# A gated linear-attention kernel: attention weights and level products laid out with the head as the innermost index

### What is the reference?

```python
for t in range(S):
    ar, ai = a_re_n[:, :, t, :, None], a_im_n[:, :, t, :, None]      # |a| clipped to 0.999
    kv = np.einsum('bhd,bhe->bhde', k[:, :, t], v[:, :, t])
    S_re, S_im = ar * S_re - ai * S_im + kv, ar * S_im + ai * S_re
    y[:, :, t] = np.einsum('bhd,bhde->bhe', q[:, :, t], S_re)
# x = y as (3072 tokens, 384), then
x = (silu(norm(x) @ w_gate) * (norm(x) @ w_val)) @ w_out             # first network, 1536 wide
out = np.maximum(np.maximum(x @ w1, x @ w2), x @ w3) @ w_out2        # second network, 768 wide
```

### What was edited?

A was laid out as head, then position; it is now position, then head. The products of a level in PSUM get the same order. So the masked copy runs over eight heads in its innermost dimension, with the mask broadcast along it. TensorE now writes the columns of a head's products to PSUM with a step of eight elements (32 bytes), and reads a head's columns of A with the same step. ScalarE writes the diagonal of a head with that step, and its copy of the last level's products is contiguous on both sides. Amounts of data, instructions and waits stay as they were.

```diff
--- before.py
+++ after.py
@@ -161,7 +161,7 @@
         V, R = (row(n).rearrange("p (t h d) -> p t h d", t=TPU, h=H) for n in (8, 9))
         QP, KP = (row(n, 2).rearrange("p (t h d) -> p t h d", t=TPU, h=H) for n in (10, 12))
         KS = row(14).rearrange("p (h d) -> p h d", h=H)
-        A = row(15, 2)[:, 0:H * P].rearrange("p (h t) -> p h t", h=H)
+        A = row(15, 2)[:, 0:H * P].rearrange("p (t h) -> p t h", h=H)
 
         QK_T, RT = sb("QK_T", [D2, 2, H, P]), sb("RT", [D2, H, P])
         QT, KT = QK_T[:, 0], QK_T[:, 1]
@@ -441,11 +441,11 @@
                     wait(act, y_ready, g)
                     act.wait_ge(pol_v, V_ALL * u + V_DIAG)
                     for h in range(H):
-                        nc.scalar.activation(A[:, h, 0:BAND], eye_band[:], ACT.Copy,
+                        nc.scalar.activation(A[:, 0:BAND, h], eye_band[:], ACT.Copy,
                                              scale=DG[:, t * H + h:t * H + h + 1]).then_inc(diag_done, 1)
                 if stage_no == OUTPUT:
                     act.wait_ge(lev_ready, LEVELS * (g + 1))
-                    nc.scalar.activation(A[0:BAND, :, BAND:P], pL[0:BAND, (LEVELS - 1) % 2, :].rearrange("p (h n) -> p h n", h=H),
+                    nc.scalar.activation(A[0:BAND, BAND:P, :], pL[0:BAND, (LEVELS - 1) % 2, :].rearrange("p (n h) -> p n h", h=H),
                                          ACT.Copy).then_inc(top_copied, 1)
                     act.wait_ge(tr_ready, 4 * g + 4)
                     nc.scalar.activation(KS[:].rearrange("p (b h) d -> p b (h d)", b=2),
@@ -645,9 +645,10 @@
                         wait(dve, lev_copied, MASKED * g + l)
                         dve.nop(nofuse=True)
                         nc.vector.copy_predicated(
-                            A[:, :, 0:BAND].rearrange("p h (n two x) -> p h n two x", two=2, x=h)[:, :, :, 1, :],
-                            masks[:, l, :].rearrange("p (n x) -> p n x", x=h).unsqueeze(1).broadcast_to([P, H, HALF >> l, h]),
-                            pL[:, l % 2, 0:H * HALF].rearrange("p (h n x) -> p h n x", h=H, x=h)).then_inc(lev_copied, 1)
+                            A[:, 0:BAND, :].rearrange("p (n two x) h -> p n two (x h)", two=2, x=h)[:, :, 1, :].rearrange(
+                                "p n (x h) -> p n x h", h=H),
+                            masks[:, l, :].rearrange("p (n x) -> p n x", x=h).unsqueeze(3).broadcast_to([P, HALF >> l, h, H]),
+                            pL[:, l % 2, 0:H * HALF].rearrange("p (n x h) -> p n x h", h=H, x=h)).then_inc(lev_copied, 1)
                 if stage_no == STATE:
                     st = 5 * u + 2 * t
                     dve.wait_ge(y_ready, g + 1)
@@ -788,12 +789,12 @@
                             pe.wait_ge(lev_copied, MASKED * g + l - 1)
                     for h in range(H):
                         if l == MASKED:
-                            m = mm(pL[0:BAND, l % 2, h * BAND:(h + 1) * BAND], KT[:, h, 0:BAND], QT[:, h, BAND:P],
+                            m = mm(pL[0:BAND, l % 2, :].rearrange("p (n h) -> p n h", h=H)[:, :, h], KT[:, h, 0:BAND], QT[:, h, BAND:P],
                                    start=True, stop=True)
                             continue
                         for band in range(2):
                             cols = slice(band * BAND, (band + 1) * BAND)
-                            m = mm(pL[cols, l % 2, h * HALF:(h + 1) * HALF].rearrange("p (n x) -> p n x", x=x), KT[:, h, cols],
+                            m = mm(pL[cols, l % 2, 0:H * HALF].rearrange("p (n x h) -> p n x h", x=x, h=H)[:, :, :, h], KT[:, h, cols],
                                    QT[:, h, cols].rearrange("p (n two x) -> p n two x", two=2, x=x)[:, :, 1, :],
                                    start=True, stop=True)
                     m.then_inc(lev_ready, 1)
@@ -814,13 +815,13 @@
                         return pL[h % 2 * BAND:h % 2 * BAND + D, 1, h // 2 * P:(h // 2 + 1) * P]
 
                     for h in range(H):
-                        m = mm(out(h), V[0:BAND, t, h, :], A[0:BAND, h, :], start=(h < 2), stop=False, skip_group_check=True)
+                        m = mm(out(h), V[0:BAND, t, h, :], A[0:BAND, :, h], start=(h < 2), stop=False, skip_group_check=True)
                     m.then_inc(y_low_rows, 1)
                     for h in range(H):
                         mm(out(h), U[:, h, :], QT[:, h, :], start=False, stop=False, skip_group_check=True)
                     wait_nop(pe, y_low_rows, g + 1)
                     for h in range(H):
-                        m = mm(out(h)[:, BAND:P], V[BAND:P, t, h, :], A[BAND:P, h, 0:BAND], start=False, stop=True, skip_group_check=True)
+                        m = mm(out(h)[:, BAND:P], V[BAND:P, t, h, :], A[BAND:P, 0:BAND, h], start=False, stop=True, skip_group_check=True)
                     m.then_inc(y_ready, 1)
                 if stage_no == STATE:
                     pe.wait_ge(tr_copied, 4 * g + 4)
```

### Where does the old version spend its time?

The page is one execution under the profiler, slowest core; times in us unless marked ns, Lnnn a source line. Parts: engine busy times, 40 slices in busy tenths (PEclk is TensorE's granted clock), DMA queues, the critical chain, the costliest instruction groups (busy, mean ns, idle before and its releaser), DMA issues. The chain is left out here.

```text
span 1457.8 us, 33161 instructions
## 1 busy us (share of the span) xinstructions
PE 1304.3 (89%) x13192; PEld 1184.7 (81%) x13192; DVE 997.7 (68%) x1450; ACT 550.6 (38%) x1014; POOL 148.5 (10%) x211
## 2 busy tenths in 40 slices
PE   0879889998988889898989989889999999999999
PEld 0778778888878888888878878888999888888888
DVE  7697987979789697897969879697646242223222
ACT  2354244454344543444443344543425221222121
POOL 0174310101001010010100101010000000000000
PEclk9999999999999999999999999999999999999999
DMA  3703012120211203012030121201031200110100
GB/s 66 231 13 72 7 23 51 38 52 18 55 20 39 51 18 72 7 34 51 19 71 7 39 45 39 51 18 29 8 125 35 66 12 32 44 43 0 43 22 22
DMA packets 159735, 61.46 MB, mean 42 GB/s; under 512 B 128624, under 2 KB 157680, under 8 KB 159600
## 3 DMA queue, kind: packets, MB, share of 16 engines
q1 hardware_dynamic: 156144, 54.68, 15.1%
q10 hardware_dynamic: 3456, 4.72, 0.9%
HBM read 45.23 MB, written 14.16 MB: 41 GB/s over the span
## 5 line engine op out<-in xcount | busy, mean ns | idle before, releaser
L796 PEld LDWEIGHTS psum<-QK_T 96*64 96x64 f32 x4608 | 152.5, 143 | 103.3 <-DVE QK_T L642 63.8
L796 PE MATMUL psum<-QK_T 96*64 96x32 f32 x4608 | 168.5, 228 | 70.0 <-DVE QK_T L642 69.0
L1044 PE MATMUL psum<-wg_hi,w_hi 128*128 128x512 f32 x648 | 201.5, 393 | 3.2 <-DVE wg_hi L1009 3.2
L1044 PEld LDWEIGHTS psum<-wg_hi,w_hi 128*128 128x128 f32 x648 | 122.8, 190 | 28.8 <-DVE wg_hi L1009 3.4
L1015 DVE TENSOR_TENSOR max<-max,psum 128x512 f32<-128x512 f32 x36 | 24.7, 687 | 177.4 <-ACT max L978 177.4
L849 PE MATMUL psum<-x_hi,wv_hi 128*128 128x256 f32 x432 | 135.9, 315 | 0.0
L849 PE MATMUL psum<-x_hi,wg_hi 128*128 128x256 f32 x432 | 135.4, 313 | 0.3 <-DVE x_lo L693 0.2
L864 PE MATMUL psum<-h_hi,wo_hi 128*128 128x256 f32 x432 | 129.7, 300 | 1.6 <-DVE h_lo L703 1.4
L703 DVE TENSOR_TENSOR h_lo<-HR,h_hi 128x256 fp32r<-128x256 f32 x144 | 69.8, 485 | 84.3 <-ACT h_hi L479 84.3
L1044 PE MATMUL psum<-wg_hi,w_lo 128*128 128x512 f32 x324 | 127.1, 392 | 0.0
L849 PE MATMUL psum<-x_hi,wv_lo 128*128 128x256 f32 x432 | 126.7, 293 | 0.0
(11 more groups left out here) (132 smaller groups left out, 3002.9 us busy)
## 6 DMA issues: line engine op xcount, KB each, us to landing
work<-in_a_re SPq DMA_DIRECT2D x24, 192.0 KB, 3.0
work<-in_a_im SPq DMA_DIRECT2D x24, 192.0 KB, 3.5
work<-in_q SPq DMA_DIRECT2D x24, 192.0 KB, 3.3
work<-in_k SPq DMA_DIRECT2D x24, 192.0 KB, 3.9
work<-in_v SPq DMA_DIRECT2D x24, 192.0 KB, 3.7
y_dram<-Y SPq DMA_DIRECT2D x48, 96.0 KB, 2.1
X<-y_dram SPq DMA_DIRECT2D x12, 384.0 KB, 4.0
x_dram<-X SPq DMA_DIRECT2D x12, 384.0 KB, 2.5
```

The costliest lines, as they stand in the source:

```text
L796: m = mm(pL[cols, l % 2, h * HALF:(h + 1) * HALF].rearrange("p (n x) -> p n x", x=x), KT[:, h, cols], QT[:, h, cols].rearrange("p (n two x ...
L1044: m = mm(pH[:, 3 * (j % 2) + b, :], w, x[:, c, :], start=(n == 0), stop=(n == 3 * KC - 1))
```

### What were the times without the change?

| | before |
|---|---|
| median of 3 runs | 1460.63 us (1460.28 to 1464.58) |
| the profiled execution | 1460.01 us |
| span of its profile | 1457.8 us |
| TensorE: matmul busy | 1304.3 us (89%) |
| TensorE: weight loads busy | 1184.7 us (81%) |
| VectorE busy | 997.7 us (68%) |
| ScalarE busy | 550.6 us (38%) |
| GpSimd busy | 148.5 us (10%) |

### What was expected?

In the attention tiles' levels VectorE was taken as full, with TensorE waiting for its scaling. Shorter masked copies free 14.4 us, an estimated 70% arrives, strided access costs nothing: 1460.6 - 10 = 1450.5 us, range 1442 to 1510.

### Did it help?

Slower: a run takes 3.0% more time than it did.

| | before | after |
|---|---|---|
| median | 1460.8 us (4 runs) | 1504.49 us (1503.92 to 1506.02, 4 runs) |
| the profiled execution; its span | 1460.01; 1457.8 us | 1503.92; 1501.7 us |
| TensorE: matmul busy | 1304.3 us | 1345.9 us |
| VectorE busy | 997.7 us | 988.8 us |

The kernel became slower: the ratio is 1.0295, 95% interval 1.0276 to 1.0314, which is 43.7 us.

A forecast was written before the change was run, and what follows sets the result against it.

The forecast's parts named there:

- way to a slower kernel: Strided reads of A double TensorE's two products, +41.5 us in 24 tiles, about 1492 us; slower by any way 0.40.
- The step that failed: TensorE's products with strided writes or reads of A go on as before, at no cost; held for near even.
- The gain on VectorE: Attention levels: masked copies of levels 0 and 1 fall to 0.42 us, 0.60 us per tile, 14.4 us in 24 tiles.
- 70% of that was to arrive: Attention levels: TensorE is almost as full (2.91 of 3.00 us), so of 14.4 us about 10 us reach the time.
- The note that was cited: Skill's cacheline note: non-contiguous PSUM access slows matmuls, and in SBUF fp32 strides beyond four elements do too; no size given.

### Why was the prediction wrong?

The forecast was 1450.5 us, about 10 us faster, in a range of 1442 to 1510 us; the kernel went from 1460.8 to 1504.5 us. The result lies inside the range only because the range took in a way to a slower kernel that the forecast held for less likely.

**The main cause.** TensorE reads the attention weights at every eighth word, 32 bytes apart, in the two products of the output stage. This alone, put into the otherwise unchanged kernel before, gave 1503.5 us (ratio 1.0315); without it the changed kernel took 1461.2 us (ratio to before 0.9994). The product over 128 columns went from 25.9 to 49.0 us of busy time in 24 tiles, the one over 64 columns from 15.6 to 27.0 us.

**The step that failed** was the judgement that these products would go on as before, since products overlap among themselves and time could hide in that. So the forecast put the cost of the strided reads at nothing; the two products grew by 34.5 us. The overlap was read from other products, those of the levels, whose 4608 records of 228 ns make 1050 us in 168.5 us of busy time. It says that records last longer than the distance between them, not that a slower stream of columns has room. In the output stage TensorE was busy for 3.50 of 3.50 us, and there everything added to a product is added to the stage. For the writes the judgement came out right: the level products' PSUM columns moved 32 bytes apart, and their busy time went from 168.5 to 170.3 us. That overlap is the reason is not shown: the same reason failed for the reads.

**The way to a slower kernel that the forecast named** was this mechanism: strided reads double the two products, +41.5 us, which against the 10 us won made 1492 us. The products grew by 34.5 us rather than 41.5, and the time by 43.7 us. The rest of the time goes with a follow-on: with the reads strided in the kernel before, VectorE waited 26.4 us more for the output products (19.5 to 45.9 us), and TensorE waited 10.4 us more for VectorE's scalings in the levels (69.0 to 79.4 us); that the one wait caused the other is inferred. In the changed kernel the second wait was 71.6 us, against 65.4 us with the same short copies and contiguous reads; its TensorE records are some 7 us longer elsewhere (41.6 us more busy, 34.5 of them in the two products), beside a mean granted clock of 0.959 against 0.963 in the profiled executions. What moved the clock was not isolated.

**The gain on VectorE** was read rightly and carried too far. The copies of levels 0 and 1 fell from 0.73 and 0.71 us to 0.43 us, the group by 13.4 us (14.4 were forecast). But 70% of that was to arrive. With only these two copies made short in the kernel before, 14.3 us of VectorE gave 5.4 us (ratio 0.9963, 0.9933 to 0.9993); VectorE then waited for TensorE's level products 18.7 us instead of 13.2. In the new layout with contiguous reads no gain was seen (0.9994, 0.9966 to 1.0021). These intervals overlap, so whether the rest of the layout eats what is left, such as ScalarE's diagonal (48.3 to 50.1 us), stays open. Its PSUM writes showed no such cost: with these contiguous too the ratio was 0.9991 (0.9963 to 1.0018).

**The note that was cited.** The Trainium skill (SBUF — State Buffer, the note on "cachelines") gives lines of 16 bytes in SBUF, the memory that A is read from, and wants at least two accesses in a line. The reads agree: 26.9 us for the product over 128 columns at 8 bytes, 48.2 at 16, 49.0 at 32. The same note calls a float32 stride of up to four elements free, as the prediction took it; here a step of four already took 48.2 us against 25.9, and the measurement decides. It also says that any non-contiguous PSUM access slows matmuls; at 32 columns of float32 the runs here do not show it (170.3 against 168.5 us).

### What carries over to other kernels?

A layout is chosen for all its readers, and the cheapest way to see the price is one line each: how far apart the words lie that each engine reads, and whether that engine is full where it reads them. Here a layout that shortened a copy by 13.4 us on an engine where most of a gain is waited away again nearly doubled two short products on an engine that was full. Reads at every second word stayed at 26.9 us against 25.9, in one execution, so a layout that interleaves by two is worth trying for such a reader; by four is not (48.2 us).

### What did the runs show of the hardware?

- A float32 matmul whose moving operand (the streamed columns) lies 8 bytes apart took nearly what it takes with neighbouring words, and almost twice as long at 16 and at 32 bytes: for 128 columns, 1.08 us for 16 records when contiguous and 2.04 us at 32 bytes; over 24 tiles 25.9, 26.9, 48.2 and 49.0 us at steps of 1, 2, 4 and 8 words (2 and 4 in one execution each). For 64 columns it was 15.6, 16.4, 26.7 and 27.0 us.
- PSUM columns written 32 bytes apart cost float32 matmuls of 32 and 64 columns nothing visible: 168.5 to 170.3 us for 4608 records of 32 columns, with a median of 223 ns both times, and 29.7 to 30.0 us for 384 records of 64.
- A masked copy of 128x256 elements on VectorE took 0.73 and 0.71 us where its innermost runs were one and two words, and 0.42 to 0.44 us with runs of four words or more. The runs of source, mask and target changed together, so which of them costs is not shown.
- The time of one kernel scatters with its mean granted clock: with contiguous reads in the new layout ten executions went from 1449.9 us at 0.968 to 1466.0 us at 0.955. That scatter is wider than the small effects here, so a single execution does not show them.
